# Attention in half-units of 64-query tiles, and the last stage's input weight loaded and split later

## What was changed

The two heads of a pair become two half-units with a PSUM bank each, all tiles of one head in one bank. Score tiles have 64 queries by 96 keys (plain) or 48 queries, padded to 64, by 80 keys (strided); a product reads the 64 rows of its own head and writes 64 partitions, alternately the lower and the upper half. The maximum, the subtraction, the exponential and the division act on all 128 partitions and on a whole half-unit, 8 times a batch in place of 14. The transposed probabilities go through two banks, one emptied by ScalarE and one by VectorE; keys are copied once, not twice. Value products take 64 queries each. The output is stored by six DMAs a batch in place of three. The four loads of w_in come after the last load of q, k and v; GpSimd splits quarters 0 and 1 before the last batch's first store, quarter 2 before its second, and quarter 3 behind the first two gathers. Removed lines of the TensorE functions are in the listing above.

```diff
-QP, KP = 96, 128
+QP = 96
 NQ = S // QP
 CL = S // DIL
 QD = CL // 2
-K0, K1 = QD, QD + WINDOW
-V1 = CL - K1
-QUADS = 14
-FIRST_QUAD = (0, 3, 6, 10)
-LAST_QUAD = (2, 5, 9, 13)
 UNITS = 16
+HU = 8
 HALF = 3 * QP
-STEP_ITEMS = [[("q", 4), ("d", 0, 0)], [("q", 5), ("q", 6)], [("q", 7), ("d", 0, 1)], [("q", 8), ("d", 1, 0)],
-              [("q", 9), ("d", 1, 1)], [("q", 10), ("q", 11)], [("q", 12), ("l", 0)], [("q", 13), ("l", 1)],
-              [("q", 14)], [("q", 15)],
-              [("p", 0, 0), ("q", 16)], [("p", 0, 1), ("q", 17)], [("p", 1, 0), ("q", 18)], [("p", 1, 1), ("q", 19)]]
+PQ, PK, PTILES = 64, 64 + WINDOW, S // 64
+PBLK = (PTILES + 1) // 2
+DQ, DK, DPARTS = 48, 48 + WINDOW, 3
+DBLK = 2 * DPARTS
+SW = 480
+PT_A = 3
+STEP_X = [[("d", 0, 0), ("d", 0, 1)], [("d", 1, 0), ("d", 1, 1)],
+          [("l", 0), ("p", 0, 0), ("p", 0, 1)], [("l", 1), ("p", 1, 0), ("p", 1, 1)]]
...
+def groups_of(u, first, last):
+    q = [] if last and u == 3 else [("q", 4 * (u + 1) + j) for j in range(4)]
+    x = [it for it in STEP_X[u] if not (first and it[0] in "dl")]
+    return q[0:2], q[2:3] + x[0:1], x[1:] + q[3:]
...
+        xo_p = at(STAGE, "xo_p", [P, PBLK, 4, D], f32)
+        xo_d = at(STAGE, "xo_d", [P, DPARTS, 2, 4, D], f32)
+        probs = [[at(STAGE, f"probs{i}{h}", [P, SW], f32) for h in range(2)] for i in range(2)]
+        PT = [at(STAGE, f"PT{i}", [PK, DBLK * P], f32) for i in range(2)]
...
-        vn = [at(WORK, f"vn{u}", [KP, NQ, 2, D + 1] if u < 2 else [K1, 2, 2, DIL, D + 1], f32) for u in range(4)]
-        QT = [at(WORK, f"QT{i}", [P, S], f32) for i in range(2)]
-        KT = [[at(WORK, f"KT{i}{half_}", [P, WINDOW + S], f32) for half_ in range(2)] for i in range(2)]
-        probs = [at(WORK, f"probs{i}", [QP, 4 * KP], f32) for i in range(2)]
-        PT = [at(WORK, f"PT{i}", [KP, 4 * QP], f32) for i in range(2)]
+        vn = [at(WORK, f"vn{u}", [PK, PTILES, 2, D + 1] if u < 2 else [DK, DPARTS, 2, DIL, D + 1], f32) for u in range(4)]
+        QT = [at(WORK, f"QT{i}", [P, S + PQ - DQ], f32) for i in range(2)]
+        KT = [at(WORK, f"KT{i}", [P, WINDOW + S], f32) for i in range(2)]
...
-            sp.dma_start(win_raw[:, 0, :], w_in[0:P, :]).then_inc(win_in, 16)
...
-                    if u == 1:
-                        sp.wait_ge(win_in, win_before)
-                        sp.sem_inc(tick, 1)
-                        sp.dma_start(win_raw[:, bass.ds(bb, 1), :], w_in.rearrange("(c p) f -> p c f", p=P)[:, bass.ds(bb, 1), :]).then_inc(win_in, 16)
+            for c in range(KD):
+                if c:
+                    sp.wait_ge(win_in, 16 * c)
+                sp.dma_start(win_raw[:, c, :], w_in[c * P:(c + 1) * P, :]).then_inc(win_in, 16)
...
-                win_split(b)
-                pool.wait_ge(o_ev, QUADS * b + 6)
-                pool.dma_start(xb[:, 0:DM // 2].rearrange("(i p) w -> p i w", p=QP), xo_p.rearrange("p i h d -> p i (h d)")).then_inc(xo_st[0], 16)
-                pool.wait_ge(o_ev, QUADS * (b + 1))
-                for t in range(2):
-                    pool.dma_start(xb[t * S // 2:(t + 1) * S // 2, DM // 2:DM].rearrange("(p r) w -> p r w", r=DIL),
-                                   xo_d[:, t].rearrange("p r h d -> p r (h d)")).then_inc(xo_st[1], 16)
+                if b == B - 1:
+                    win_split(0)
+                    win_split(1)
...
+                pool.wait_ge(o_ev, HU * b + 4)
+                whole = (PBLK - 1) * P
+                pool.dma_start(xb[0:whole, 0:DM // 2].rearrange("(i p) w -> p i w", p=P),
+                               xo_p[:, 0:PBLK - 1].rearrange("p i h d -> p i (h d)")).then_inc(xo_st[0], 16)
+                pool.dma_start(xb[whole:S, 0:DM // 2], xo_p[0:S - whole, PBLK - 1].rearrange("p h d -> p (h d)")).then_inc(xo_st[0], 16)
+                if b == B - 1:
+                    win_split(2)
+                pool.wait_ge(o_ev, HU * (b + 1))
+                xd = xb[:, DM // 2:DM].rearrange("(a q c r) w -> c r q a w", q=DQ, c=2, r=2)
+                for c in range(2):
+                    for r in range(2):
+                        pool.dma_start(xd[c, r], xo_d[PQ * c:PQ * c + DQ, :, r].rearrange("p a h d -> p a (h d)")).then_inc(xo_st[1], 16)
...
             gather_x(sorted_tok[:, 1:2])
+            win_split(3)
             pool.wait_ge(route_done, 1)
...
+            def scores(b, u):
                 pe.wait_ge(unit_ev, b * UNITS + 4 * (u + 1))
...
+                if not (isinstance(b, int) and b * HU + u == 0):
+                    pe.wait_ge(sub_done, b * HU + 2 * u)
+                nt, nk = blocks(u)
+                for h in range(2):
+                    pe.matmul(bank[h][:, 0:SW].rearrange("p (t c) -> p t c", t=nt), ident16, (m_plain if u < 2 else m_dil)[:, :, :],
+                              start=True, stop=False)
+                last = [None, None]
                 if u < 2:
...
+                    tiles = [(t % 2, t // 2, PQ * t) for t in range(PTILES)]
                 else:
...
+                    tiles = [(c, DPARTS * hh + a, HALF * hh + CL * c + DQ * a) for hh in range(2) for a in range(DPARTS) for c in range(2)]
+                for i, (g, j, at_) in enumerate(tiles):
+                    for h in range(2):
+                        rows = slice(D * h, D * h + D)
+                        last[h] = pe.matmul(bank[h][PQ * g:PQ * g + PQ, j * nk:(j + 1) * nk], QT[u % 2][rows, at_:at_ + PQ],
+                                            KT[u % 2][rows, at_:at_ + nk], start=False, stop=(i >= len(tiles) - 2))
+                for h in range(2):
+                    last[h].then_inc(s_done, 1)
+            def transposed(b, m):
+                u, h = m // 2 % 4, m % 2
+                nt, nk = blocks(u)
+                pr = probs[u % 2][h]
+                pe.wait_ge(exp_done, b * HU + (m + 1))
+                for part, bk, ev in ((range(PT_A), 2, pt_a), (range(PT_A, nt), 3, pt_b)):
+                    if not (isinstance(b, int) and b * HU + m == 0):
+                        pe.wait_ge(ev, b * HU + m)
+                    for i, j in enumerate(part):
+                        rows = PQ if u < 2 and j == PBLK - 1 else P
+                        last = pe.transpose(bank[bk][0:nk, i * P:i * P + rows], pr[0:rows, j * nk:(j + 1) * nk], ident[0:rows, 0:rows])
+                    last.then_inc(t_done, 1)
+            def values(b, m):
+                u, h = m // 2 % 4, m % 2
+                nt, nk = blocks(u)
+                pe.wait_ge(pt_a, b * HU + (m + 1))
+                pe.wait_ge(pt_b, b * HU + (m + 1))
+                if isinstance(b, int) and b * HU + m == 0:
                     pe.wait_ge(v_ready, V_READY)
...
+                full = 64 if u < 2 else 96
+                if h == 0:
+                    pe.wait_ge(v_in[u], b * full + (full if m >= 0 else 0))
+                if not (isinstance(b, int) and b * HU + m < 2):
+                    pe.wait_ge(o_ev, b * HU + (m - 1))
+                for j in range(nt):
+                    for g in range(2):
+                        if u < 2:
+                            t = min(2 * j + g, PTILES - 1)
+                            c0, vt = PQ * t, vn[u][:, t, h, :]
+                        else:
+                            c0, vt = P * j + PQ * g, vn[u][:, j % DPARTS, j // DPARTS, 2 * g + h, :]
+                        last = pe.matmul(bank[4 + h][PQ * g:PQ * g + PQ, j * (D + 1):(j + 1) * (D + 1)], PT[h][0:nk, c0:c0 + PQ], vt,
+                                         start=True, stop=True)
                 last.then_inc(pv_done, 1)
             def batch(b, behind, last=False):
                 rings = ring(not behind, last)
...
+                for u in range(4):
+                    groups = groups_of(u, not behind, last)
+                    lag = u >= 1 or behind
+                    scores(b, u)
+                    for it in groups[0]:
                         item(b, it, rings)
...
+                    if lag:
+                        transposed(b, 2 * u - 2)
+                    for it in groups[1]:
+                        item(b, it, rings)
+                    if lag:
+                        transposed(b, 2 * u - 1)
+                    for it in groups[2]:
+                        item(b, it, rings)
+                    if lag:
+                        values(b, 2 * u - 2)
+                        values(b, 2 * u - 1)
...
+                dst = QT[u % 2][:, c0:c0 + HALF] if j < 2 else KT[u % 2][:, WINDOW + c0:WINDOW + c0 + HALF]
+                nc.scalar.activation(dst, src[:, 0:HALF], ACT.Copy).then_inc(unit_ev, 1)
+            def pt_copy(b, m):
+                u, h = m // 2 % 4, m % 2
+                nk = blocks(u)[1]
+                act_e.wait_ge(t_done, b * (2 * HU) + (2 * m + 1))
+                if not (isinstance(b, int) and b * HU + m < 2):
+                    act_e.wait_ge(pv_done, b * HU + (m - 1))
+                nc.scalar.activation(PT[h][0:nk, 0:PT_A * P], bank[2][0:nk, 0:PT_A * P], ACT.Copy).then_inc(pt_a, 1)
...
```

(219 more changed lines are left out.)

152 lines of the change are left out of this document (61 added, 91 removed).

## The computation

```
def _attn_ref(q, k, v):
    scores = scale * np.matmul(q, k.transpose(0, 1, 3, 2))
    rel = pos[:, None] - pos[None, :]
    mask_plain = (rel >= 0) & (rel < window)
    mask_dil = (rel >= 0) & (rel < window * dilation) & (rel % dilation == 0)
    ...
    attn = np.exp(scores)
    attn = attn / (np.sum(attn, axis=-1, keepdims=True) + 1e-09)
    return np.matmul(attn, v)
def _moe_ref(x, modality_id, w_gate, modality_bias, w1, w2):
    logits = x @ w_gate + modality_bias[modality_id]
    e_idx = np.argmax(logits, axis=1)
    ...
        h = np.maximum(x[mask] @ w1[e], 0.0)
        out[mask] = gate_w[mask, None] * (h @ w2[e])
def _moe2_ref(x, w_in, w_out):
    h = x @ w_in
    beta = 1.0
    neg = h <= -beta
    pos = h >= beta
    g = np.where(pos, h, np.where(neg, 0.0, (h + beta) ** 2 / (4.0 * beta)))
    return (g @ w_out).astype(np.float32)
```

## The kernel as it stood

| | before |
|---|---|
| time, median of 3 | 882.89 us (877.55 to 883.67) |
| profiled execution, its time and its span | 878.38 us, 876.7 us |
| TensorE busy | 812.5 us (93%) |
| VectorE, ScalarE, GpSimd busy | 384.7, 359.3, 123.0 us |
| chain that ended last | TensorE 84%, VectorE 4%, ScalarE 3%, DMA 3% |

### One profiled run, no edit

How to read it: one execution, slowest core, us unless ns; L and a number is a source line. 1 busy time by engine, 2 the same in 40 slices (tenths; PEclk the granted TensorE clock), 3 DMA queues, 4 the chain that set the end, 5 groups by cost and what they waited for, 6 DMA issues and landing times.

```text
span 876.7 us, 15429 instructions
## 1 busy us (share of the span) xinstructions
PE 812.5 (93%) x5603; PEld 710.8 (81%) x5604; DVE 384.7 (44%) x773; ACT 359.3 (41%) x703; POOL 123.0 (14%) x178
## 2 busy tenths in 40 slices
PE   5999998186999999899999999999999999999994
PEld 4999997065888888687888898888888888899993
DVE  3878777841222112524454334443433444344441
ACT  4778775231222222524543333343333344344431
POOL 3341330011111011114100110020011001011001
PEclk9999999588999999999999999999999999999997
DMA  8986741395111112461123354242235424010000
GB/s 173 214 190 172 196 119 54 119 271 79 48 36 39 44 48 72 131 145 36 49 96 96 139 183 140 102 169 99 97 136 182 145 100 134 4 37 37 1 1 36
DMA packets 85894, 91.37 MB, mean 104 GB/s; under 512 B 53972, under 2 KB 59604, under 8 KB 85332
## 3 DMA queue, kind: packets, MB, share of 16 engines
q1 hardware_dynamic: 77380, 70.99, 28.1%
q0 software_dynamic: 5728, 14.71, 5.9%
q10 hardware_dynamic: 2736, 4.98, 1.7%
HBM read 75.69 MB, written 14.96 MB: 103 GB/s over the span
## 4 chain that ended last, share of the span: by engine, by line
PE 84%; DVE 4%; ACT 3%; issue 3%; DMA 3%; POOL 1%; POOLq 0%; ACTq 0%; SPq 0%; DVEq 0%
PE bank L888 21%; PE bank L890 21%; PE bank L889 21%; PE bank L790 5%; PE bank L818 3%; PE bank L971 2%; PE bank L953 2%; PE bank L900 2%; PE bank L803 2%; PE bank L780 1%; DMA xt<-x_tokens,who 1%; DMA token_by_row<-sorted_tok 1%; PE bank L983 1%; PE bank L873 1%; PE bank L743 1%
## 5 line engine op out<-in xcount | busy, mean ns | idle before, releaser
L1211 ACT ACTIVATE above<-bank,minus 128x384 f32<-128x384 f32 x96 | 55.8, 581 | 175.1 <-DVE ramp L1466 175.1
L1474 DVE TENSOR_TENSOR ramp<-ramp,above 128x384 f32<-128x384 f32 x96 | 53.6, 558 | 103.5 <-ACT ramp L1212 103.5
L1408 DVE TENSOR_TENSOR hT_l<-bank,hT_h 128x512 fp32r<-128x512 f32 x36 | 24.9, 691 | 142.7 <-ACT hT_h L1130 142.7
L1478 DVE TENSOR_TENSOR g_l<-ramp,g_h 128x384 fp32r<-128x384 f32 x96 | 53.6, 558 | 73.2 <-ACT g_h L1232 73.2
L1466 DVE TENSOR_SCALAR ramp<-bank 128x384 f32<-128x384 f32 x96 | 53.4, 556 | 66.1 <-PE bank L890 66.1
L1232 ACT ACTIVATE g_h<-ramp 128x384 fp32r<-128x384 f32 x96 | 50.4, 525 | 72.5 <-DVE ramp L1474 42.2
L888 PE MATMUL bank<-yT_a,win_h 128*128 128x384 f32 x192 | 64.7, 337 | 0.7 <-DVE yT_a L1459 0.7
L890 PE MATMUL bank<-yT_a,win_l 128*128 128x384 f32 x192 | 64.8, 337 | 0.0
L890 PE MATMUL bank<-yT_b,win_l 128*128 128x384 f32 x192 | 64.8, 337 | 0.0
L888 PE MATMUL bank<-yT_b,win_h 128*128 128x384 f32 x192 | 64.6, 337 | 0.0
L888 PE MATMUL bank<-w_h,xT_h 128*128 128x512 f32 x144 | 58.7, 408 | 6.3 <-DVE w_l L1398 3.5
(11 more groups left out here) (221 smaller groups left out, 1786.8 us busy)
## 6 DMA issues: line engine op xcount, KB each, us to landing
sw<-in_moe_w SPq DMA_DIRECT2D x64, 512.0 KB, 5.5
raw<-in_moe_w SPq DMA_DIRECT2D x16, 512.0 KB, 6.6
y_sorted<-y_sb ACTq DMA_DIRECT2D x19, 256.0 KB, 5.5
qn<-in_q SPq DMA_DIRECT2D x32, 144.0 KB, 3.2
kn<-in_k SPq DMA_DIRECT2D x32, 144.0 KB, 3.7
yraw<-y_sorted SPq DMA_DIRECT2D x6, 768.0 KB, 6.4
win_raw<-in_moe_w_in SPq DMA_DIRECT2D x4, 1024.0 KB, 8.2
vn<-in_v SPq DMA_DIRECT2D x16, 144.0 KB, 2.7
```

The source lines that it names most:

```text
L1211: nc.scalar.activation(above[f % 2], u_bank[f % 3][:, 0:TG], ACT.Relu, bias=minus1).then_inc(r_done, 1)
L1408: nc.vector.tensor_tensor(hT_l[:, cs, :].rearrange("p c t -> p (c t)"), bank[3 + half_][:, :], hT_h[:, cs, :].rearrange("p c t -> p (c t)" ...
L1474: nc.vector.tensor_tensor(ramp[f % 2], ramp[f % 2], above[f % 2], ALU.add).then_inc(g_done, 1)
L1478: nc.vector.tensor_tensor(g_l[f % 2], ramp[f % 2], g_h[f % 2].bitcast(f32), ALU.subtract).then_inc(gl_done, 1)
```

## Measured

Faster: a run takes 1.1% less time than it did.

The changed kernel takes 872.49 us (median of 12 runs, 869.5 to 875.92) against 882.88 us (877.55 to 886.55): the ratio is 0.9889, 95% interval [0.9869, 0.9908], 10.4 us or 1.1% faster. I had forecast 859.

The account below looks back on a forecast made before the run. TensorE was taken to limit the steady attention batches. From 882.9 us, 28 saved by faster batches and 5 lost to the drain and last split gave about 860; predicted 859 us, 8 in 10 between 845 and 874.

Parts of the forecast that it names:

- faster batches: In attention: batches of 26 to 27 us against 34.3; three full batches and a shorter last one save about 28 us.
- the drain: At the end of the attention's last batch: coarser after the change, costing about 2 us.
- the last split of w_in: Ahead of the first token store: four pairs of operations, 7.7 us, partly hidden, counted as 3 us.
- TensorE sets the pace of the batches: In steady attention batches TensorE is the limit, busy 29.14 of 30 us; VectorE and ScalarE 22.5 each.
- narrow tiles that write different output partitions overlap: In attention's score and value products: about threefold overlap, estimated 10 to 11 us a batch for both.
- w_in's loads no longer take their share of a batch's DMA time: In attention batches: DMA engines hold about 27 us of packets, less w_in's, so a batch takes 26 to 27 us.
- the delay hides behind weight loads that slow the store: At the first token store: part of the last split's 7.7 us is hidden, leaving 3 us counted.
- The way to slower: In attention: narrow tiles don't overlap, a batch takes 40 us, the kernel near 912 us; slower by over 1%: 0.07.

## Looking back

### Why the prediction was right in direction and wrong in size

The forecast was a gain of 24 us: 28 from faster batches, less 2 for the drain at the end of the last batch and 3 for the last split of w_in. Measured were 10.4, inside the range. The main cause of the outcome: the new attention brings the last logit product 19.7 us forward (150.60 to 130.92), and the stretch from there to the point where TensorE has the tokens of the third gather (GpSimd's fetch of a tile's tokens) grows by 9.2 us (55.6 to 64.8), because GpSimd now splits the last two quarters of w_in between the attention's last stores and the first token store (its DMA of a tile's token numbers to DRAM). With these two splits moved among the expert tiles, and nothing else changed, that stretch took 54.6 us and the kernel 862.22 us in place of 872.49, 19.8 us below the kernel before in the median of its own runs (882.06); the intervals of the two ratios, 0.9731 to 0.9809 and 0.9869 to 0.9908, don't overlap.

Two terms of the sum failed, by about as much: 26 us were forecast at the last logit product where 19.7 came, and a loss of 3 us behind it where 9.2 came.

- That TensorE sets the pace of the batches, and that narrow tiles that write different output partitions overlap: right. Score tiles fell from 220 to 54 ns, value tiles from 130 to 66. Both sum to 9.8 us a batch; the forecast was 10 to 11. A batch takes 27.66 us, slightly more than the forecast of 26 to 27.
- That three full batches and a shorter last one save 28 us, less 2 for the drain: this term failed, since 19.7 were measured at the last logit product. Each steady batch gave 6.5 us where 7.3 to 8.3 were forecast (34.3 less 26 to 27). The first logit product came only 4.4 us earlier (60.02 to 55.66). In the second batch TensorE waited 1.84 us for k at 38 us and then had a mean granted clock of 0.83 from 40 to 50 us; by my estimate that is another 1.7 us, 0.17 of these 10. From the first scores of that batch to its logit product it took 18.6 us, in the third 15.1. From the product inside the last batch to the last product of all, with the drain, 2.3 us were gained (22.3 to 20.0 us). I had seen that the DMA engines hold some 27 us of packets a batch, but spread that evenly. The wait for k is not the whole of it: in two other runs with the same attention TensorE didn't wait there, its products in the first batch took up to 1.8 times as long, and the first logit product came at 55.5 and 55.9 us. What holds back the first batches stays open.
- That w_in's loads no longer take their share of a batch's DMA time: right, and worth more than I gave it. With the old schedule of w_in, a quarter loaded and split in each batch, put back under the new attention the first logit product came 8.2 us later, after a wait of 6.65 us for k. The kernel then took 871.82 us, the same within the intervals: the move paid there what it cost behind the attention.
- That the last split costs 3 us: this is the other term that failed, and half of the work was left out of it. The prediction put one split of 7.7 us ahead of the first token store and took most of it for hidden behind weight loads. Measured, that store came 14.3 us after the second gather in place of 5.8; of these 8.5 us, 2.6 came back before the third gather was issued. The third quarter's split, to which the prediction gave no price, runs beside the routing, where a subtraction took 1.44 us in place of 0.35 and the last logit product to the first gather 21.3 us in place of 19.1; and it delays the last attention store, behind which the first expert's weights are loaded (147.8 us; 141.9 with both splits moved). Both splits together cost 10.3 us, or 15.1 with the next expert's second weight load held back. What each costs alone isn't settled: with the last quarter's split alone moved the kernel took 867.86 us, with an interval that reaches from 863 to 872, and the stretch behind the last logit product stayed at 64.8 us; the third quarter's was not moved alone. With the old attention the whole move of w_in, loads and splits, cost only 0.42% (885.88 us, some 4 us).
- That the delay hides behind weight loads that slow the store: some of it came back, 2.6 us, but the one load that was tried is not the reason. With the next expert's second weight load held until after the gather, the gather still took 10.9 us to land, with the DMA engines at a share of 0.10 to 0.47, and the time didn't fall (873.15 us).
- The way to slower, tiles that don't overlap, with 912 us, is ruled out by the 54 ns a score tile.

Open: why the third gather takes 10 to 17 us to land, while the median between 140 and 400 us of the changed kernel is 3.5. It stands 1.8 us behind a token store in GpSimd's queue. The fourth, 2.6 us behind one, took 8.7 us (197.65 to 206.33):

```profile
195.07 0.55 POOL L662 DMA_DIRECT2D token_by_row<-sorted_tok  x1 [10.26 <-DMA token_by_row<-sorted_tok]
...
197.65 1.00 POOL L635 DMA_INDIRECT xt<-x_tokens,who  x1 [1.56 <-PE bank L891]
...
206.33 0.18 POOL L654 COPY who<-sorted_tok 128x1 int32 x1 [1.31 <-DMA xt<-x_tokens,who]
```

The sixth, 11.1 us behind one, took 3.6. That the store is the reason was not tried. With the last split moved alone the store came 7.3 us earlier and the gather landed 4.6 us slower, so its delay also varies with what I did not isolate.

### What to carry to other kernels

Work that is moved off one critical stretch has to be placed by what follows it on the same engine, not only by where the engine looked idle: in the changed kernel GpSimd was idle for 10 us of the routing and for 8 us of most expert tiles, but the splits were put ahead of the stores and gathers that TensorE waits for next. When a stage gets faster, check first the loads of its second round, which are issued behind those of the first: here the loads of w_in, put back among them, cost 8.2 us at the first logit product. And price a moved step by its whole chain, from the event that starts it to the engine that waits.

### What the hardware showed that I had not expected

A store of 128 four-byte token numbers takes 7.5 to 12.2 us from issue to landing in the changed kernel between 140 and 260 us, median 8.3; a 512 KB weight load there has a median of 6.9. With the last split moved alone one gather of 128 rows took 16.5 us, and the median of that execution between 140 and 400 us is 3.4. A VectorE subtraction of 0.35 us took 1.44 us beside one GpSimd operation.
